# State times x weights and scores as eight fp32 products in parts of the TensorE array, formed per batch

## The edit

State x weights is now made for each batch by itself, a 512-column chunk at a time, from the raw weights and the raw state: eight fp32 products, one per head, each with 64 contraction rows and 32 output rows, so that it takes its own 64x32 part of the array. Head quad q picks the rows (and the PSUM bank), head j the 32 columns. The scores of state rows (SC) take the same form. Splitting the weights and the state (w_hi, w_low, stw_hi, stw_low, first_sw) goes; weights of all 8 batches are loaded anew (48 loads of 1 MB into a ring of four, where 48 loads of 512 KB were). Results leave PSUM as whole 128x512 tiles, one copy and one subtraction each, where two of 64 rows were. State reading is four column parts of 32 (a2T stationary, x moving, 64 columns) with one transpose per batch (ST) behind it. At the start only chunk 0 of batch 0 is formed ahead of the first stage a. At the end of the first part, the first up product of the early expert blocks goes ahead of the last stage b; the gather of x rows and the scatter of y wait later in their GpSimd code, behind the copies of the indices.

```diff
-        SWT = sb("state_w", [P, 8, 2, 2, 512], F32R)
+        SWT = sb("state_w", [P, 3, 2, 2, 512], F32R)
+        ring = sb("w_ring", [P, RING, KT, 512], F32)
+        at_sb = sb("attention", [P, 2, S], F32)
+        st_in = sb("st_in", [P, 2, 4, NS], F32)
+        stf = sb("st_first", [P, 4, 2, NS], F32)
+        sr_sb = sb("sr_sb", [P, 2, D], F32)
...
+        def sw_time(b, c):
+
+            return 0 if (b, c) == (0, 1) else 12 * b + 2 * c - 3
+
+        SW_AT = {sw_time(b, c): (b, c) for b in range(8) for c in range(CH)}
+
+        FIRST = {2: ((), (), (("SC", 0, 0, 0), ("SC", 0, 1, 0))),
+                 4: ((("A2T", 0, 0, 0),), (), (("SR", 0, 0, 0),)),
+                 5: ((), (), (("A2T", 0, 1, 0),)),
+                 6: ((("SC", 1, 0, 0), ("SC", 1, 1, 0)), (), (("SR", 0, 1, 0),)),
+                 8: ((), (), (("ST", 0, 0, 0), ("A2T", 1, 0, 0))),
+                 9: ((), (), (("SR", 1, 0, 0),)),
+                 10: ((), (), (("A2T", 1, 1, 0),)),
+                 11: ((), (), (("SR", 1, 1, 0),))}
...
+            if b == 0 and f in FIRST:
+                before, between, behind = (list(part) for part in FIRST[f])
+            if 0 < b < 7:
+                if f == 0:
+                    before += [("SC", b + 1, q, 0) for q in range(2)]
+                for q in range(2):
+                    if f == 4 + 2 * q:
+                        before.append(("A2T", b + 1, q, 0))
+                        behind.append(("SR", b + 1, q, 0))
+                if f == 8:
+                    behind.append(("ST", b + 1, 0, 0))
+                if b == 1 and f == 2:
+                    behind.append(("ST", 1, 0, 0))
             if 12 * b + f in SW_AT:
-                n, h = SW_AT[12 * b + f]
-                before.append(("SW", n, h, 0))
-                (before if n == 0 and f % 2 else between if n == 0 else behind).append(("SW", n, h, 1))
-            if b == 0 and f in FIRST_STEPS:
-                behind.append(FIRST_STEPS[f])
+                n, c = SW_AT[12 * b + f]
+                before += [("SW", n, c, q) for q in range(2)]
...
+        def sw_slot(b, c):
+            return (CH * b + c) % 3
...
+            def load_ring(i):
+                sp.dma_start(ring[:, i % RING, :, :], w_ab[i % CH]).then_inc(ring_loaded[i % RING], 16)
...
-                for rows, dst in sw_places(n, h, p, 0):
-                    copy(dst[rows, :], m_bank(step)[rows, :]).then_inc(swhi_done, 1)
+                copy(SWT[:, sw_slot(b, c), 0, q, :], m_bank(step)[:, :]).then_inc(swhi_done, 1)
...
-            def stw_low(pr):
-                dve.wait_ge(stw_hi_done, pr + 1)
-                V.tensor_tensor(swl[:, :, :], sw_raw[:, :, :], swh[:, :, :].bitcast(F32), ALU.subtract).then_inc(stw_split, 1)
-
-            def sw_low(n, h, p):
-                step = ("SW", n, h, p)
-                highs = sw_places(n, h, p, 0)
-                for m, (rows, dst) in enumerate(sw_places(n, h, p, 1)):
-                    dve.wait_ge(swhi_done, n * 48 + h * 4 + 2 * p + m + 1 - 8)
-                    last = V.tensor_tensor(dst[rows, :], m_bank(step)[rows, :], highs[m][1][rows, :].bitcast(F32), ALU.subtract)
-                last.then_inc(m_freed(step), 1)
+                V.tensor_copy(sr_sb[:, n, :], m_bank(step)[:, 0:D]).then_inc(m_freed(step), 1)
+
+            def turned_s(b):
+                step = ("ST", b, 0, 0)
+                m_wait(dve, step)
+                V.tensor_copy(sread[:, :, b * NS:(b + 1) * NS],
+                              m_bank(step)[:, 0:P].rearrange("p (j n) -> p j n", n=NS)).then_inc(m_freed(step), 1)
+
+            def sw_low(b, c, q):
+                step = ("SW", b, c, q)
+                dve.wait_ge(swhi_done, 2 * (CH * b + c) + q + 1)
+                V.tensor_tensor(SWT[:, sw_slot(b, c), 1, q, :], m_bank(step)[:, :],
+                                SWT[:, sw_slot(b, c), 0, q, :].bitcast(F32), ALU.subtract).then_inc(m_freed(step), 1)
...
-                own_ = b == 0 and n == 1
-                if kind == "SC":
-                    pe.wait_ge(xt1_loaded if own_ else xt_loaded, 16 if b == 0 else 16 * (2 * b + n))
-                    pe.wait_ge(stbd_loaded, 16 * (b + 1))
-                    for j in range(2):
-                        last = T.matmul(bank[:, :], stbd[:, n, j, :], (xt_in1 if own_ else xt_in)[:, j, :],
-                                        start=j == 0, stop=j == 1)
+                if kind in ("SC", "SW"):
+                    second = n if kind == "SC" else p
+                    if second:
+                        return
+                    wait(pe, m_free[(u + 1) % 2], (u + 1) // 2)
+                    banks = [bank, M[(u + 1) % 2]]
+                    pe.wait_ge(st_loaded[b % 2], 16 * (b // 2 + 1))
+                    if kind == "SC":
+                        if b:
+                            pe.wait_ge(xt_loaded, 16 * b)
+                        moving = xt_in
+                    else:
+                        pe.wait_ge(ring_loaded[(CH * b + n) % RING], 16 * ((CH * b + n) // RING + 1))
+                        moving = ring[:, (CH * b + n) % RING, :, :]
+                    for j in range(4):
+                        for q in range(2):
+                            rows = slice(q * D, q * D + D)
+                            last = T.matmul(banks[q][j * NS:(j + 1) * NS, :], st_in[rows, b % 2, j, :], moving[rows, j, :],
+                                            start=True, stop=True)
+                    last.then_inc(m_done, 2)
+                    return
                 elif kind == "A2T":
                     pe.wait_ge(const_loaded, 16)
                     pe.wait_ge(a2_norm, 2 * b + n + 1)
-                    last = turn(bank, a2_1 if own_ else a2)
+                    last = turn(bank, a2[:, n, :])
                 elif kind == "SR":
-                    pe.wait_ge(xn1_loaded if own_ else xn_loaded, 16 if b == 0 else 16 * (2 * b + n))
+                    pe.wait_ge(xn_loaded[n], 16 * (b + 1))
                     m_read(pe, ("A2T", b, n, 0))
-                    xn, at_ = (xn_in1, a2T_1) if own_ else (xn_in, a2T)
-                    for j in range(2):
-                        place = j if b % 2 == 0 else 1 - j
-                        for c in range(4):
-                            last = T.matmul(bank[:, j * 2 * NS:(j + 1) * 2 * NS], xn[:, c, j * P:(j + 1) * P],
-                                            at_[:, c, place * 2 * NS:(place + 1) * 2 * NS], start=c == 0, stop=c == 3)
-                elif kind == "SW":
-                    h, k = n, p
-                    pe.wait_ge(stw_split, b + 1)
-                    pe.wait_ge(wlo_done, 24 * b + 2 * h + 2 - 4)
-                    kk = 2 * (h % 2) + k
-                    last = three(bank[:, :], swh[:, kk, :], swl[:, kk, :], WH[:, h % 4, k, :], WL[:, h % 4, k, :], True, True)
+                    for c in range(4):
+                        for j in range(4):
+                            last = T.matmul(bank[j * NS:(j + 1) * NS, 0:D], a2T[:, n, c, j * NS:(j + 1) * NS],
+                                            xn_in[:, n, c, j * D:(j + 1) * D], start=c == 0, stop=c == 3)
+                elif kind == "ST":
+                    for q in range(2):
+                        m_read(pe, ("SR", b, q, 0))
+                    last = turn(bank, sr_sb[:, :, :].rearrange("p q d -> p (q d)"), 1)
...
+                scored = PS[n][:, :].rearrange("p (t q j n) -> p t q j n", t=2, q=2, j=4)
+                for t in range(2):
+                    for j in range(4):
+                        at0 = (2 * n + t) * P
+                        last = T.matmul(scored[:, t, :, j, :], xt_in[:, j, at0:at0 + P], stf[:, j, :, :],
+                                        start=True, stop=True)
+                last.then_inc(sct_done, 1)
...
+            def first_turn(q):
+                pe.wait_ge(const_loaded, 16)
+                pe.wait_ge(a_norm, 2)
                 for t in range(4):
-                    for j in range(2):
-                        last = T.matmul(PS[n][:, t * P:(t + 1) * P], (xt_in1 if n else xt_in)[:, j, t * P:(t + 1) * P],
-                                        stbd[:, n, j, :], start=j == 0, stop=j == 1)
-                last.then_inc(sct_done, 1)
-
-            def first_sw(h, half):
-                pe.wait_ge(stw_split, 1)
-                for p in range(2):
-                    pe.wait_ge(wlo0_done, 4 * half + 2 * h + p + 1)
-                    three(first_bank(h, half, p), swh[:, 2 * h + p, :], swl[:, 2 * h + p, :],
-                          WH[:, h, p, HALVES[half]], WL[:, h, p, HALVES[half]], True, True).then_inc(sw0_done, 1)
-
-            def first_turn(n):
-                pe.wait_ge(const_loaded, 16)
-                pe.wait_ge(a_norm, n + 1)
-                turn(PS[4 + n], at_sb1 if n else at_sb).then_inc(aT_ready, 1)
+                    at0 = t % 2 * 2 * P + q * P
+                    last = T.transpose(PS[4 + q][:, t * P:(t + 1) * P], at_sb[:, t // 2, at0:at0 + P], ident[:, :])
```

(174 more changed lines are left out.)

230 lines of the change are left out of this document (75 added, 155 removed).

## The program it belongs to

```python
scores = x @ state.T / 8;  a  = softmax(scores);   xread = a  @ state      # per batch and head
scores2 = state @ x.T / 8; a2 = softmax(scores2);  sread = a2 @ x
rows = concat([xread, sread], rows).to (8 * 544, 512)                       # heads side by side
x1 = ((rows @ w_a) * (rows @ w_b)) @ w_out                                  # w_a, w_b: 512 x 1536
out = top-1 of 8 experts, each relu(x1 @ w1[e]) @ w2[e], with gates         # w1: 512 x 1024
```

## Baseline

| what | value |
|---|---|
| measured time, median of 3 | 1226.17 us |
| profiled execution: its time, span | 1228.89 us, 1227.1 us |
| TensorE matmul busy | 1200.9 us, 98% |
| VectorE, ScalarE, GpSimd busy | 668.5, 529.6, 456.4 us |
| share of the chain that ended last on TensorE | 90% |
| DMA moved | 118.33 MB, mean 96 GB/s |
| granted TensorE clock, mean | 0.993 of 2.4 GHz |
| span and TensorE busy, 287 to 412 us (about one batch) | 125.0 us, 125.0 us |

### Its profile

One profiled execution on the slowest core, in us unless ns is written; L12 is line 12 of the kernel. 1 busy time (PEld: TensorE's weight loads), 2 busy tenths in 40 slices (PEclk: granted clock), 3 DMA queues, 4 the chain that ended last, 5 costly groups with the idle time before them and its releaser, 6 DMA issues.

```text
span 1227.1 us, 18661 instructions
## 1 busy us (share of the span) xinstructions
PE 1200.9 (98%) x6658; PEld 1003.0 (82%) x6659; DVE 668.5 (54%) x1231; ACT 529.6 (43%) x974; POOL 456.4 (37%) x516
## 2 busy tenths in 40 slices
PE   8999999999999999999999999999899999999997
PEld 5777888877878877887888888889788788888887
DVE  6667667667667677577554355732542725225221
ACT  6755545545445445445533255421532614114110
POOL 5864434334335335344435365312122322222122
PEclk9999999999999999999999999999999999999999
DMA  7433222222213212222121051541441815111111
GB/s 260 150 104 120 87 77 86 70 86 87 69 61 104 77 61 87 77 69 87 52 75 64 18 200 52 201 157 51 167 167 51 294 44 185 43 43 51 34 52 38
DMA packets 46612, 118.33 MB, mean 96 GB/s; under 512 B 6784, under 2 KB 7040, under 8 KB 46528
## 3 DMA queue, kind: packets, MB, share of 16 engines
q1 hardware_dynamic: 38416, 95.07, 22.4%
q0 software_dynamic: 8128, 22.34, 5.4%
HBM read 99.52 MB, written 19.13 MB: 97 GB/s over the span
## 4 chain that ended last, share of the span: by engine, by line
PE 90%; DVE 3%; DMA 2%; issue 2%; ACT 1%; POOL 1%; ACTq 0%; DVEq 0%; SPq 0%; POOLq 0%
PE bank L1318 28%; PE bank L1320 27%; PE bank L1319 27%; PE bank L1313 3%; PE bank L1350 2%; PE bank L1337 2%; DMA xg<-x_rows,gather_cur 1%; PE bank L1367 1%; DVE weights L1107 1%; PE bank L1553 1%; ACT weights L669 1%; DMA stw_raw<-st_w 1%; POOL w_lo L581 0%; DVE state_w L1028 0%; DVE y1p L1037 0%
## 5 line engine op out<-in xcount | busy, mean ns | idle before, releaser
L599 POOL TENSOR_TENSOR glo<-g_sb,ghi 128x512 fp32r<-128x512 f32 (+1 forms) x108 | 133.5, 1236 | 389.0 <-ACT ghi L669 388.8
L1318 PE MATMUL bank<-w_out,ghi 128*128 128x512 f32 x408 | 172.9, 424 | 0.9 <-POOL glo L599 0.9
L669 ACT ACTIVATE state_w<-bank 64x512 fp32r<-64x512 f32 (+1 forms) x200 | 114.9, 574 | 106.7 <-PE bank L1320 103.9
L1320 PE MATMUL bank<-w_out,glo 128*128 128x512 f32 x408 | 159.8, 392 | 0.0
L1319 PE MATMUL bank<-w_out,ghi 128*128 128x512 f32 x408 | 159.6, 391 | 0.0
L1318 PE MATMUL bank<-aT_hi,state_w 128*128 128x512 f32 x384 | 152.9, 398 | 0.9 <-DVE state_w L981 0.7
L1320 PE MATMUL bank<-aT_hi,state_w 128*128 128x512 f32 x384 | 150.1, 391 | 0.0
L1319 PE MATMUL bank<-aT_lo,state_w 128*128 128x512 f32 x384 | 149.9, 390 | 0.0
L1028 DVE TENSOR_TENSOR state_w<-bank,state_w 64x512 fp32r<-64x512 f32 x184 | 126.4, 687 | 42.7 <-ACT state_w L669 39.6
L551 POOL TENSOR_TENSOR w_lo<-w_raw,w_hi 128x512 fp32r<-128x512 f32 x108 | 143.6, 1351 | 0.0
L1164 DVE TENSOR_TENSOR g_sb<-bank,a_sb 128x512 f32<-128x512 f32 (+1 forms) x108 | 71.0, 657 | 115.6 <-PE bank L1320 96.6
(11 more groups left out here) (201 smaller groups left out, 2549.0 us busy)
## 6 DMA issues: line engine op xcount, KB each, us to landing
raw<-w SPq DMA_DIRECT2D x30, 1024.0 KB, 5.7
w_raw<-w_ab SPq DMA_DIRECT2D x56, 512.0 KB, 3.6
x_rows<-y_sb SPq DMA_DIRECT2D x34, 256.0 KB
xt_in<-x_t SPq DMA_DIRECT2D x16, 512.0 KB, 3.5
xn_in<-x_n SPq DMA_DIRECT2D x16, 512.0 KB, 3.5
w_out_raw<-w_o POOLq DMA_DIRECT2D x12, 256.0 KB, 2.9
stbd<-st_bd SPq DMA_DIRECT2D x8, 256.0 KB, 3.8
w_spare_raw<-w_ab SPq DMA_DIRECT2D x4, 512.0 KB, 4.5
```

Of the source, the lines that this page charges most:

```text
L599: pool.tensor_tensor(glo[:, f % 2, 0:cols], g_sb[:, 0:cols], ghi[:, f % 2, 0:cols].bitcast(F32), ALU.subtract).then_inc(g_split, 1)
L669: return nc.scalar.activation(dst, src, ACT.Copy)
L1318: T.matmul(acc, hi_s, hi_m, start=start, stop=False)
L1320: return T.matmul(acc, lo_s, hi_m, start=False, stop=stop)
```

## A guess before measuring

TensorE was taken as the bound; 26 us saved on groups, 3 at the start, 2 to 3 at the end and gathers, less about 1 for transposes, was given as 1194 us, between 1165 and 1222 us 8 times in 10.

## Timing with the edit

The kernel now needs 3.3% less time.

The kernel after takes 1187.05 us (median of 4 runs, 1184.9 to 1188.17) against 1226.55 us before on the same chip (1225.81 to 1228.07): a ratio of 0.9674, 95% interval 0.9656 to 0.9692, 39.5 us less.

What follows compares the result with a forecast made beforehand.

Steps and rivals of the forecast that it cites:

- TensorE bounds the first part, work taken from it shortens the kernel one for one: First to last copy of stage a: TensorE, busy for all of 287 to 412 us, is the limit; other engines are not.
- The group's price of 1.2 us: State x weights and scores: 56 groups at 0.85 us plus 0.35 us make 67 us instead of 93, saving 26 us.
- The way to a slower kernel: Groups: fp32 second halves hold up the next part's product, 3.8 us each, 215 us in all, kernel some 1345 us; slower: 0.21.
- State reading would stay about where it is: State reading steps: 30.5 us busy before, expected about unchanged; the extra transpose costs about 1 us in all.
- The start 3 us earlier: Kernel start: first copy of stage a, at 23.77 us before, comes 3 us sooner with no weight splitting in front.
- 2 to 3 us at the end of the first part and in the gathers: End of the first part, up to the last copy of stage a, and the gathers: may give 2 to 3 us.

## Afterwards

### Why the prediction was right in direction and size, and where its sum was off

**The cause.** The kernel became 39.5 us faster (1226.55 to 1187.05 us) because small fp32 products that take separate parts of the array run at the same time. Before, the state x weights and score steps filled the whole 128x128 array with a block-diagonal state, and state reading with pairs of heads. Now a group of eight 64x32 products costs 1.22 us in the stream of TensorE, little more than one fp32 product of 512 columns (0.85 us). With the row parts taken away, by zeros in the other 64 rows, the group lasted 1.94 us instead of 1.09 and the kernel was 46 us slower than after the change, so a little slower than before it; with the column parts taken away it lasted 3.70 us, and the kernel took 1335.9 us, slower than before the change. The copies, splits and loads of the change were all still in place in those two, so they are not what pays; all that they can have brought in the stretch where the groups lie is the 3.7 us by which TensorE's idle time fell.

**TensorE bounds the first part, work taken from it shortens the kernel one for one: right.** From the first copy of stage a to the last (23.8 to 757.8 us before, 24.5 to 716.4 us after) the kernel shrank by 42.1 us. Counted by the cost of a step in the stream, in that stretch: 92 state x weights steps of 0.68 us and 16 score steps of 1.71 us became 55 groups of 1.22 us, 90 to 67 us; 16 state reading steps went from 1.78 us (324.88 to 327.12 us in the trace before, less two spacings of 0.23 us) to 0.77 us, 28.5 to 12.3 us; and TensorE's idle time in it went from 4.7 to 1.0 us. That is 23 + 16 + 4 = 43 us, less 1 us for the eight new transposes of the state reading result, 0.11 us each by the same reckoning (325.18 - 324.61 - 0.46 in the trace after): 42 us. The idle time is the most that the lighter work of the other engines can have brought in this stretch; the forecast put it at nothing.

**The group's price of 1.2 us, from one product of 0.85 us and 0.35 us for changing to small parts and back: right.** It measured 1.22 us, 0.37 us more than the 0.85 us that one fp32 product streams for. The 0.35 us was an estimate from the pipeline fill, 0.16 us on each side. What the runs show is that the addition belongs to the small parts: the old score step, two full-size fp32 products between the same neighbours, cost 1.71 us, twice 0.85, and had no such addition, while the group with whole rows cost 2.07 us, 0.36 us above 1.71. The Trainium skill says on the page "TensorEngine Tiling (Array Packing)", section "Tiling Modes", that a change of tiling mode drains the TensorE; these costs agree with it. For all 56 groups the saving over the old steps was put at 26 us; the same count with the measured 1.22 us gives 24 us.

**The way to a slower kernel, in which the second half of an fp32 product holds up the next part's product, so that a group takes 3.8 us: did not happen.** In slices of 0.03 us eight records start within 0.09 us and the other eight about 0.45 us later, together. An fp32 product is one instruction of the program and two records of the trace, and as far as the starts show, the halves queue only in their own part. The Trainium skill's page "TensorE: Matmul & The Clock Gate", section "Part 3: Packing small matmuls — row/col tiling", gives a span of one product plus about 4 ns for every further one. By that an fp32 group would last 1.01 + 0.03 = 1.04 us, an estimate (0.85 us of stream plus the 0.16 us by which a product's duration exceeds its spacing here); the trace has 1.09 us, so it agrees to within 0.05 us.

**State reading would stay about where it is: wrong, the largest miss.** It was left at its 30.5 us of busy time, though the change gave it four column parts too. Its step fell from 1.78 to 0.77 us, 16 us in all. With its 16 products all put in one part, same sizes and same operands, a step cost 2.10 us, more than before, and the kernel was 19 us slower than after the change; so it takes the parts, the smaller weight loads alone do not bring it. Put back whole as it was before, state reading made the stretch from the first copy of stage a to the last 14.5 us longer. The kernel's time rose by only 8 us. In the profiled execution 4.4 us of the difference came back behind that stretch, where a stop of TensorE in the experts' code was 2.65 instead of 5.22 us and no products at the lower clock level followed it; whether the kernel's code shortened that stop is open.

**The start 3 us earlier: wrong, it came 0.8 us later.** The first copy of stage a went from 23.77 to 24.53 us. The timeline of the kernel after, VectorE and TensorE at the start:

```profile
6.08 7.06 PE L1341 MATMUL bank<-st_first,xt_in 128*128 128x64 f32 x32 [0.79 <-DMA st_first<-st_first]
...
13.17 0.69 DVE L883 TENSOR_REDUCE mx<-bank 128x16 f32<-128x512 f32 x1 [2.00 <-PE bank L1341]
...
14.77 1.96 PE L1249 MATMUL bank<-w_ring,st_in 64*32 64x512 f32 x16
...
17.47 0.69 DVE L926 TENSOR_TENSOR state_w<-bank,state_w 128x512 fp32r<-128x512 f32 x1 [1.07 <-ACT state_w L618]
...
18.08 0.68 DVE L867 TENSOR_REDUCE sum<-attention 128x16 f32<-128x512 f32 x1
...
20.12 1.06 PE L1350 MATMUL bank<-ident,attention 128*128 128x128 f32 x8 [0.37 <-DVE attention L873]
```

The splitting that had kept the first stage a waiting is gone, but the first scores now finish at 13.1 us, where they did at 9.9 us (7.82 us and 2.05 us of duration in the trace before), and the transposes wait for both halves of the softmax: it ends at 20.0 us where it ended at 16.3 us. Two things made that chain late. The 32 records of the first scores took 7.06 us, 0.22 us each. In the kernel with state reading in one part, whose start is the same code, the first 16 took 1.97 us (0.12 us each, granted clock 1.00), and the other 16, behind a wait of 2.23 us for the second half of x, 3.68 us (0.23 us each, granted clock 0.50). So in the kernel after they ran at the pace of the lower level, though its granted clock reads 1.00 there. And in VectorE's code the subtraction for the first state x weights tile stands ahead of the second half of the softmax: VectorE was through with the first half at 16.40 us, waited 1.07 us for the high copy of that tile, subtracted it, and only at 18.08 us began the sum of the second half, whose input ScalarE had finished at 15.25 us. The forecast took away one chain and did not ask when the next one ends.

**2 to 3 us at the end of the first part and in the gathers: 1.3 us.** From the last copy of stage a to the end it was 469.3 us and is 468.0 us, 1.3 us less. The one large stop of TensorE there is in both, 4.21 us before and 5.22 us after, and its first products come at half clock in both (0.43 us apart).

**The sum.** The forecast's terms, 26 us for the groups, 3 at the start and 2 to 3 at the end, less 1 for the transposes, are about 30.5 us and give 1196 us, not the 1194 us that it ends on; nothing in it accounts for the other 2 us. The profiled executions show 16 us and 4 us that were not counted (state reading and TensorE's idle time), against 3 us too much for the groups (one of them ran in the start), 3.8 us too much at the start and 1 us at the end: 12 us more than the terms, 42.5 us for a span that fell by 42.7 us. The median fell by 39.5 us, because the profiled execution of the kernel before, 1228.89 us, lies 2.3 us above its median and that of the kernel after, 1186.21 us, 0.8 us below its own. So the miss of 7 us is what was left of larger errors that partly cancelled, and its smallness is luck. Range and direction held because the largest doubt, whether the parts run side by side, was decided the right way.

### What to carry to other kernels

Where TensorE is the bound and an operand is padded with zeros to fill the array, count the parts: eight fp32 products of 64x32 cost 1.22 us here, the same eight with whole rows 2.07 us (297.85 - 295.32 - 0.46) and with whole columns 3.83 us (308.48 - 304.19 - 0.46). Gather them in one group between full-size products, since each group here cost about 0.37 us beyond what it streamed for. And price every step whose tile shape a change alters, also the one described in half a line.

### What the runs showed of the hardware that was not expected

- Small weight loads without the parts brought nothing: 16 products of 128x32 weights and 64 columns in one part cost 2.10 us, 0.13 us each, and the eight of 128x128 weights and 64 columns that do the same work 1.78 us, 0.22 us each.
- Both kinds of parts count: with four column parts instead of one the group lasts 1.09 instead of 3.70 us, with two row parts instead of one 1.09 instead of 1.94 us.
- Going from full-size products to a group in small parts and back added about 0.37 us; two full-size fp32 products at the same place added nothing (1.71 us, twice 0.85).
- Stops of TensorE of 4.2 to 5.3 us in the experts' code were followed in five kernels by products at the lower clock level, 0.43 us apart instead of 0.23, for 2.7 to 5.7 us. One of 2.65 us was not, and one of 2.66 us in another kernel was.
